# Both up-projections by seven block products in place of eight, in tiles of 768 tokens

**Profile.** One profiled execution on the slowest core, in us unless ns is written; L12 is line 12 of the kernel. 1 busy time (PEld: TensorE's weight loads), 2 busy tenths in 40 slices (PEclk: granted clock), 3 DMA queues, 4 the chain that ended last, 5 costly groups with the idle time before them and its releaser, 6 DMA issues.

```text
span 1073.9 us, 19103 instructions
## 1 busy us (share of the span) xinstructions
PE 998.6 (93%) x6812; PEld 880.5 (82%) x6813; DVE 475.4 (44%) x992; ACT 441.1 (41%) x782; POOL 302.5 (28%) x212
## 2 busy tenths in 40 slices
PE   4899999999954989999989899999999999999995
PEld 3666666667634989999889899999999999999995
DVE  6888888888853233344432342212212222222111
ACT  5877777777830244444544352112111121121110
POOL 4444543554332513555554430100100100100101
PEclk9999999999985999999999999999999999999998
DMA  4121323132503334544544621000000000000000
GB/s 172 65 98 56 129 78 120 65 131 77 210 23 125 133 119 164 202 175 162 179 165 185 257 102 31 30 1 30 30 1 30 29 0 29 29 0 1 30 1 29
DMA packets 36386, 93.75 MB, mean 87 GB/s; under 512 B 9263, under 2 KB 26436, under 8 KB 31740
## 3 DMA queue, kind: packets, MB, share of 16 engines
q1 hardware_dynamic: 23004, 54.41, 14.3%
q0 software_dynamic: 8160, 32.72, 8.6%
q10 hardware_dynamic: 5184, 6.10, 1.7%
HBM read 78.49 MB, written 14.72 MB: 87 GB/s over the span
## 4 chain that ended last, share of the span: by engine, by line
PE 60%; issue 3%; DVE 2%; DMA 2%; ACTq 1%; ACT 1%; POOL 0%; SPq 0%; DVEq 0%; POOLq 0%
PE bank L981 15%; PE bank L982 15%; PE bank L983 15%; PE bank L1106 5%; PE bank L1108 5%; PE bank L1107 4%; DVE weights_lo L1207 1%; PE bank L1041 1%; DMA rows<-token_rows,ordered_token 1%; DMA tile_y<-ordered_yT 1%; ACTq L935 1%; DVE h_lo L1219 0%; ACT h_hi L1150 0%; DVE x_lo L1213 0%; ACTq L1167 0%
## 5 line engine op out<-in xcount | busy, mean ns | idle before, releaser
L981 PE MATMUL bank<-tile_y_hi,weights_hi 128*128 128x384 f32 x576 | 194.5, 338 | 2.9 <-DVE tile_y_lo L1231 2.9
L982 PE MATMUL bank<-tile_y_lo,weights_hi 128*128 128x384 f32 x576 | 194.7, 338 | 0.0
L983 PE MATMUL bank<-tile_y_hi,weights_lo 128*128 128x384 f32 x576 | 194.3, 337 | 0.0
L1246 DVE TENSOR_TENSOR ab<-bank,a_sb 128x384 f32<-128x384 f32 x72 | 40.2, 558 | 301.7 <-ACT a_sb L1179 301.7
L1179 ACT COPY a_sb<-bank 128x384 f32<-128x384 f32 x72 | 34.5, 479 | 317.4 <-PE bank L983 317.4
L1423 POOL DMA_INDIRECT out<-out_sb,token_at x18 | 17.7, 984 | 396.4 <-DVE out_sb L1239 392.8
L486 ACT ACTIVATE exp<-scores,negmax_tau 128x576 f32<-128x576 f32 x144 | 103.3, 744 | 47.7 <-DVE negmax_tau L582 46.8
L582 DVE TENSOR_REDUCE negmax_tau<-scores 128x1 f32<-128x576 f32 x144 | 105.1, 755 | 21.9 <-PE scores L336 20.7
L275 POOL TENSOR_TENSOR qk_lo<-raw_qk,qk_hi 128x704 fp32r<-128x704 f32 (+2 forms) x45 | 74.8, 1664 | 138.8 <-ACT qk_hi L507 138.8
L981 PEld LDWEIGHTS bank<-tile_y_hi,weights_hi 128*128 128x128 f32 x576 | 108.6, 189 | 5.7 <-DVE tile_y_lo L1231 3.0
L982 PEld LDWEIGHTS bank<-tile_y_lo,weights_hi 128*128 128x128 f32 x576 | 108.6, 189 | 3.2
(11 more groups left out here) (182 smaller groups left out, 1959.2 us busy)
## 6 DMA issues: line engine op xcount, KB each, us to landing
weights_raw<-in_w SPq DMA_DIRECT2D x10, 2048.0 KB, 8.5
weights_raw<-in_w POOLq DMA_DIRECT2D x10, 2048.0 KB, 7.8
raw_qk<-in_qk SPq DMA_DIRECT2D x15, 1040.0 KB, 5.0
values<-in_vg SPq DMA_DIRECT2D x16, 392.0 KB, 3.1
tile_y<-ordered_yT SPq DMA_DIRECT2D x6, 768.0 KB, 5.2
token_rows<-work SPq DMA_DIRECT2D x16, 256.0 KB, 2.5
ordered_yT<-y ACTq DMA_DIRECT2D x7, 540.0 KB, 4.5
ordered_yT<-y ACTq DMA_DIRECT2D x2, 684.0 KB, 5.4
```

Of the source, the lines that this page charges most:

```text
L981: nc.tensor.matmul(out, wh, ah, start=first, stop=False)
L982: nc.tensor.matmul(out, wh, al, start=False, stop=False)
L983: return nc.tensor.matmul(out, wl, ah, start=False, stop=last)
L1246: nc.vector.tensor_tensor(g[f % 2][:, :], b_ps[f % 2], a_sb[f % 2][:, :], ALU.mult).then_inc(s_g, 1)
```

**Starting point.**

- time, median of 3 runs (lowest, highest): 1073.71 us (1073.11, 1073.82)
- time of the profiled execution: 1075.62 us
- span of the profiled execution: 1073.9 us
- PE busy: 998.6 us, 93% of the span
- DVE busy: 475.4 us, 44%
- ACT busy: 441.1 us, 41%
- POOL busy: 302.5 us, 28%
- matmuls of 384 columns in the last stage: 3 x 576
- matmuls of 512 columns in the last stage: 3 x 216

**Reference program.**

```python
def reference(...):
    x = attention(q, k, v, tau)                 # 4 x 8 heads of 576 x 64, then 2304 x 512
    x = mixture(x, w_gate, w1, w2)              # top-1 of 8 experts, 512 -> 1024 -> 512
    a = x @ w_a                                 # 2304 x 512 @ 512 x 1536
    b = x @ w_b                                 # 2304 x 512 @ 512 x 1536
    return (a * b @ w_out).astype(np.float32)   # 1536 -> 512
```

**Modification.** The tile is 768 tokens, in two halves, and the weights a and b of a chunk of 128 features form a 2 x 2 block matrix (two halves of the 512 inputs; a or b). Its product with the 2 x 2 blocks of the tile is made by a Strassen-Winograd scheme: seven block products (2 x 3 matmuls of 384 columns each) in place of eight. GpSimd makes the sums of tile blocks once for a tile and those of weight blocks for each chunk; both are split into high and low parts. The products go in turn to two PSUM banks; ScalarE copies two of them, and VectorE and GpSimd add them up. The raw weights of a chunk (768 KB) are loaded for each of 36 steps, and split anew. Six PSUM banks hold the output of a tile. The splits of the first tile are made in the last expert window. The loop over tiles is unrolled. The core of the diff:

```diff
-MT = 384
+MT = 768
+HT = MT // 2
 MS = MT // P
 MTILES = N // MT
 FC = F2 // P
+STEPS = MTILES * FC
+SUMS = 7
+OPERANDS = ((0, 0), (1, 1), (5, 5), (4, 3), (3, 4), (6, 2), (2, 6))
...
+        even_ps, odd_ps = bank[0][:, 0:HT], bank[1][:, 0:HT]
+        o_ps = [bank[2 + i] for i in range(MS)]
...
+        p1, u2, p5, u3 = (part(name, raw_at, 6656 + i * HT, P, HT) for i, name in
+                          enumerate(("product1", "sum2", "product5", "sum3")))
...
+        tile_parts = (yraw[:, 0:2, 0:HT], yraw[:, 2:4, 0:HT], yraw[:, 2:4, HT:MT],
+                      x_sum[0][:, :, :], x_sum[1][:, :, :], x_sum[0][:, :, :], x_sum[1][:, :, :])
+        sums_before = (0, 0, 0, 1, 2, 3, 4)
...
+                def load_chunk(q):
+                    if q < 2:
+                        sp.wait_ge(s_wlo1, 4 * E)
+                        sp.wait_ge(s_wlo2, 4 * E)
+                    else:
+                        sp.wait_ge(s_w3lo, 4 * (q - 2) + 3)
+                        sp.wait_ge(s_w3sum, 3 * (q - 1))
+                    sp.dma_start(w3_raw[q % 2][:, :], io["w3"][q % FC]).then_inc(s_w3[q % 2], 16)
+                def load_tile(t):
+                    sp.wait_ge(s_st, load(sp, T_NEEDED, t, 1, E * WMAX) * 16 + 16)
+                    if t:
+                        sp.wait_ge(s_tile_lo, SUMS * t)
+                        sp.wait_ge(s_ost, 16 * MS * (t - 1)) if t > 1 else None
+                    sp.dma_start(yraw[:, :, :], yT[:, :, t * MT:(t + 1) * MT]).then_inc(s_yraw, 16)
...
+                def product(q, j):
+                    n, b = q // FC, q // FC % 2
+                    x, w = OPERANDS[j]
+                    out = (even_ps, odd_ps)[j % 2]
+                    if j == 0:
+                        pe.wait_ge(s_w3lo, 4 * q + 1)
+                        if q % FC == 0:
+                            pe.wait_ge(s_tile_lo, SUMS * (n + 1))
+                        at_least(pe, s_add, 5 * q)
+                    elif j == 2:
+                        pe.wait_ge(s_w3lo, 4 * q + 4)
+                        pe.wait_ge(s_copy, 2 * q + 1)
+                    elif j == 5:
+                        pe.wait_ge(s_copy, 2 * q + 2)
+                    elif j >= 3:
+                        pe.wait_ge(s_add, 5 * q + (1, 2, 3, 3)[j - 3])
+                    for k in range(2):
+                        last = three(out, ab_hi[q % 2][:, w, k, :], ab_lo[q % 2][:, w, k, :], tile_hi[b][:, x, k, :],
+                                     tile_lo[b][:, x, k, :], k == 0, k == 1)
+                    last.then_inc(s_p, 1)
...
+                for q in range(STEPS):
+                    for j in range(SUMS):
+                        product(q, j)
+                    if q:
+                        down(q - 1)
+                down(STEPS - 1)
...
+                def tile_hi_unit(t, j):
+                    if j == 0:
+                        act.wait_ge(s_yraw, 16 * (t + 1))
+                    if sums_before[j]:
+                        act.wait_ge(s_xsum, 4 * t + sums_before[j])
+                    nc.scalar.copy(tile_hi[t % 2][:, j, :, :], tile_parts[j]).then_inc(s_tile_hi, 1)
+                def chunk_hi(q, k):
+                    if k == 0:
+                        act.wait_ge(s_w3[q % 2], 16 * (q // 2 + 1))
+                        at_least(act, s_p, SUMS * (q - 1))
+                    if k == 2 and q > 2:
+                        multiplied_out(act, q - 3)
+                    if k == 3:
+                        act.wait_ge(s_w3sum, 3 * (q + 1))
+                    hi, _, raw = chunk_parts(q)[k]
+                    nc.scalar.copy(hi, raw).then_inc(s_w3hi, 1)
...
+                        if final and f:
+                            tile_hi_unit(0, f - 1)
...
+                def copied(q, j, out, ps):
+                    act.wait_ge(s_p, SUMS * q + j)
+                    nc.scalar.copy(out[:, :], ps).then_inc(s_copy, 1)
+                def chunk(q):
+                    at_least(act, s_add, 5 * q)
+                    copied(q, 1, p1, even_ps)
+                    if q + 1 < STEPS:
+                        for k in range(3):
+                            chunk_hi(q + 1, k)
+                    at_least(act, s_b2, 2 * q)
+                    copied(q, 4, p5, odd_ps)
+                    if q + 1 < STEPS:
+                        chunk_hi(q + 1, 3)
+                    unit = tile_unit_at(q)
+                    if unit:
+                        if unit == (1, 0):
+                            act.wait_ge(s_st, windows_in_all(act) * 16 + 16)
+                        tile_hi_unit(*unit)
+                    act.wait_ge(s_g, q + 1)
+                    if q > 1:
+                        multiplied_out(act, q - 2)
+                    nc.scalar.copy(gh[q % 2][:, :], g[:, :]).then_inc(s_gh, 1)
...
+                def scaled(n, s):
+                    if s == 0:
+                        at_least(dve, s_ost, 16 * MS * n)
+                    dve.wait_ge(s_o, MS * n + s + 1)
+                    nc.vector.tensor_scalar(out_sb[:, s, :], o_ps[s][:, :], gate[:, n * MS + s:n * MS + s + 1], None,
+                                            ALU.mult).then_inc(s_os, 1)
...
+                def chunk(q):
+                    n, f = q // FC, q % FC
+                    dve.wait_ge(s_p, SUMS * q + 2)
+                    dve.wait_ge(s_copy, 2 * q + 1)
+                    nc.vector.tensor_tensor(a_sb[:, 0:HT], odd_ps, p1[:, :], ALU.add).then_inc(s_add, 1)
+                    dve.wait_ge(s_p, SUMS * q + 3)
+                    nc.vector.tensor_tensor(u2[:, :], even_ps, p1[:, :], ALU.add).then_inc(s_add, 1)
+                    if f == 1 and n:
+                        for s in range(3, MS):
+                            scaled(n - 1, s)
+                    if q + 1 < STEPS:
+                        for k in range(3):
+                            chunk_lo(q + 1, k)
+                    dve.wait_ge(s_p, SUMS * q + 5)
+                    dve.wait_ge(s_add, 5 * q + 2)
+                    nc.vector.tensor_tensor(u3[:, :], even_ps, u2[:, :], ALU.add).then_inc(s_add, 1)
+                    dve.wait_ge(s_p, SUMS * q + 6)
+                    dve.wait_ge(s_b2, 2 * q + 1)
+                    nc.vector.tensor_tensor(b_sb[:, 0:HT], odd_ps, b_sb[:, 0:HT], ALU.add).then_inc(s_add, 1)
+                    dve.wait_ge(s_p, SUMS * q + 7)
+                    dve.wait_ge(s_add, 5 * q + 3)
+                    nc.vector.tensor_tensor(a_sb[:, HT:MT], even_ps, u3[:, :], ALU.add).then_inc(s_add, 1)
+                    dve.wait_ge(s_add, 5 * q + 5)
+                    dve.wait_ge(s_b2, 2 * q + 2)
+                    nc.vector.tensor_tensor(g[:, :], a_sb[:, :], b_sb[:, :], ALU.mult).then_inc(s_g, 1)
+                    if q + 1 < STEPS:
+                        chunk_lo(q + 1, 3)
+                    dve.wait_ge(s_gh, q + 1)
+                    nc.vector.tensor_tensor(gl[q % 2][:, :], g[:, :], gh[q % 2][:, :].bitcast(F32),
+                                            ALU.subtract).then_inc(s_gl, 1)
+                    unit = tile_unit_at(q)
+                    if unit:
+                        tile_lo_unit(*unit)
+                    if f == 0 and n:
+                        for s in range(3):
+                            scaled(n - 1, s)
...
+                def tile_sum(t, j):
+                    a11, a12, a21, a22 = (yraw[:, k:k + 2, c:c + HT] for c in (0, HT) for k in (0, 2))
+                    if j == 0:
+                        pool.wait_ge(s_yraw, 16 * (t + 1))
+                        at_least(pool, s_tile_lo, SUMS * t)
+                    elif j >= 2:
+                        pool.wait_ge(s_tile_lo, SUMS * t + j + 2)
+                        pool.wait_ge(s_xsum, 4 * t + j)
+                    x, y, op = ((a11, a21, ALU.subtract), (a21, a22, ALU.add), (x_sum[1][:, :, :], a11, ALU.subtract),
+                                (a12, x_sum[0][:, :, :], ALU.subtract))[j]
+                    nc.gpsimd.tensor_tensor(x_sum[j % 2][:, :, :], x, y, op).then_inc(s_xsum, 1)
...
+                def chunk_sums(q):
+                    raw, sums = w3_raw[q % 2], w3_sum[q % 2]
+                    quarter = lambda c: raw[:, c:c + 256].rearrange("p (k f) -> p k f", k=2)
+                    pool.wait_ge(s_w3[q % 2], 16 * (q // 2 + 1))
+                    at_least(pool, s_w3lo, 4 * (q - 1))
+                    b12_b22 = raw[:, 512:1024].rearrange("p (s k f) -> p s k f", s=2, k=2)
+                    b11_b12 = raw[:, 0:512].rearrange("p (s k f) -> p s k f", s=2, k=2)
+                    b11_b12 = bass.AP(b11_b12.tensor, b11_b12.offset, [list(b11_b12.ap[0]), [512, 2], [P, 2], [1, P]])
+                    nc.gpsimd.tensor_tensor(sums[:, 0:2, :, :], b12_b22, b11_b12, ALU.subtract).then_inc(s_w3sum, 1)
+                    pool.wait_ge(s_w3sum, 3 * q + 1)
+                    nc.gpsimd.tensor_tensor(sums[:, 2, :, :], quarter(768), sums[:, 0, :, :], ALU.subtract
+                                            ).then_inc(s_w3sum, 1)
...
```

(132 more changed lines are left out.)

174 lines of the change are left out of this document (52 added, 122 removed).

**After the run.** The kernel now needs 1.5% less time.

The changed kernel took 1059.28 us (median of four runs, 1057.07 to 1060.51) against 1073.41 us before (median of four, 1072.66 to 1073.82). It is faster: by 14 us, a quotient of 0.9868, going by the medians, and by 16.5 us going by the ratio estimated from all runs, 0.9846, whose 95% interval (0.9812 to 0.9881) takes in the other. The profiled execution has a span of 1056.7 us, 17.2 us under that of before.

The account below looks back on a forecast made before the run. The prediction took the number of TensorE matmuls to set the last stage's time: 1073.7 - 37.8 + 3 (u3) + 4.5 (output scalings) + 2 (expert window) + 1 (stores), about 1046 us, with 1037 to 1058 in 8 cases of 10.

Parts of the forecast that it names:

- Main cause of the gain: Last stage, TensorE: six of 48 matmuls of 384 columns gone in each of 36 steps, 216 x 0.175 = 37.8 us saved.
- I allow 3 us over all steps: Last stage: u3, which releases the seventh product, stands behind three weight subtractions with nearly no slack; 3 us lost.
- It fits: Each 11.4 us step: VectorE's some 9.7 us and GpSimd's 2.4 plus 1.8 us of new work fit beside TensorE's matmuls.
- The two behind the three output scalings: Last stage: three output scalings, some 744 ns each, precede u3 twice, costing 2.2 us each time; 4.5 us in the sum.
- The price of these sums: GpSimd, each step of the last stage: 1024 elements of sums were put at 2.4 us.
- about 5 us lost and 2.9 saved: Last expert window: tile splits wait for GpSimd's sums behind four weight splits of 2.46 us; net 2 us added.
- The wait of 2.9 us at the stage's start: Start of the last stage: TensorE's one wait of note before the change, 2.9 us, counted as saved.
- The tail: End of the kernel: six stores in place of three end 1 us later.
- The way to a slower kernel that the prediction names: Bank hand-offs and VectorE's queue stretch every step by over 1.05 us; at 1.3 us each, 1083 us; chance of slower 0.04.

**Why the prediction was right in direction and short in size.**

The forecast was 1046 us with a range of 1037 to 1058; the time was 1059.28 us, 1.3 us above the range (0.9846 of the 1073.7 us that the forecast started from would be 1057.2 us, just inside it). That the kernel would be faster, and by what, was right; two terms of what it costs were too small, and one was not in the sum.

- Main cause of the gain, right: six of 48 matmuls a step are gone, 216 in all, at 0.1746 us each, 37.7 us (forecast 37.8). With the first product made twice in each step, so that eight products are back in the new structure, the last stage took 460.8 us instead of 430.4, and waits and low clock fell by 7.0 us at the same time: together 37.4 us.
- The step that failed is the term "I allow 3 us over all steps" for the sum u3, which VectorE makes from the fifth product; it frees the bank of the seventh product and stands behind three weight subtractions. I had put VectorE at 9.7 of 11.4 us a step and concluded "It fits". On average it does, with room to spare (8.6 us of 12.0, and 7.3 of 11.4 in an ordinary step); in single steps it doesn't, as the subtractions take longer while GpSimd makes weight sums. The waits for u3 were 12.3 us in nine steps, where 3 + 4.5 = 7.5 were in the sum. The two behind the three output scalings took 1.6 us each, 3.2 (forecast 4.5). The other seven took 9.1 us (forecast 3): in these seven steps GpSimd's weight sums ran for 1.7 to 3.2 us between u2, the sum before, and u3 (for 0.04 us at most in the others), and two subtractions took up to 3.27 us instead of 1.02. With the weight sums shrunk to 8 elements, and VectorE's queue unchanged, the seven waits were gone and the stage took 416.1 us instead of 430.4. With u3 put ahead of the subtractions alone, all nine waits for u3 were gone, but 5.6 us of waits came up at other hand-offs of VectorE, and the stage took 421.2 us.
- What I missed there is when GpSimd runs. In 29 of 36 steps its weight sums were over, to 0.2 us, when VectorE's subtractions began. It came late where six indirect stores (771 to 779 us) or the sums of the next tile stood ahead of the weight sums, and in the second step, which follows the first without a down projection between them. The price of these sums was too low as well: 1771 + 1000 + 784 ns a step, 3.6 us, where I had 2.4.
- The clock was not in the sum. TensorE was at 2.4 GHz (granted clock 1.00) ahead of the waits; behind the two longest waits, of 2.3 and 2.4 us, the granted clock fell to a mean of 0.66 over 5 us. Low clock cost 4.4 us in the stage (1.8 before), 3 to 3.4 of it behind these two waits. With the weight sums thin it was 0.5 us. The Trainium skill, in "TensorE: Matmul & The Clock Gate", Part 1, names two levels of the clock, 1.2 and 2.4 GHz; the trace agrees, as 512-column matmuls behind the wait started 0.427 us apart, against 0.228 us elsewhere.
- The last expert window: about 5 us lost and 2.9 saved were in the sum, and in the profile the stage started 3.5 us later. With GpSimd's sums of the first tile made on 4 of 384 columns the window took 32.3 us in place of 36.6, so about 4.3 us were lost there; the size was about right, though profiles of the same window code spread from 35.3 to 39.6 us. The path was right in part: the sum that ScalarE waited for 3.4 us for stood behind four weight splits, as forecast, but also for 4.8 us behind the first chunk's weight sums, which the forecast did not have there. The wait of 2.9 us at the stage's start was gone, as forecast. The window was 1.6 us longer than before; the remaining 1.8 us of the late start lie ahead of it, and their cause stays open.
- The tail grew by 1.6 us (forecast 1).
- Added up from the profiles: -37.7 + 14.3 (waits) + 2.6 (clock) - 1.5 (remainder) + 3.5 (start) + 1.6 (tail) = -17.2 us, against the -27 us forecast; by the medians it was -14 us. The 3 us between the two come from which executions were profiled: that of before took 1075.62 us, 2.2 above its median, and that of the changed kernel 1058.38 us, 0.9 below its own.
- The way to a slower kernel that the prediction names, every step stretched by over 1.05 us, did not come about: waits and clock add 16.9 us in 36 steps, 0.47 us each. (The 1083 us it gave for 1.3 us a step left out its own 3 us for the window and the tail.)

**What to carry to other kernels.**

Taking matmuls away from a stage that TensorE bounds pays their full price, but the additions and splits that replace them come with hand-offs. When only two banks alternate, look at what stands ahead of the operation that frees a bank, and move it behind; here that alone shortened the stage by 9.2 of 430.4 us, though the subtractions then ran beside GpSimd in most steps and took longer. Price VectorE's SBUF operations by the steps in which GpSimd runs beside them, not by the mean (two subtractions took 1.02 us in an ordinary step and 3.27 us in the worst), and follow where GpSimd's queue puts its work after stores and other rare items. The gain of fewer products was 37.7 us, and more than half of it was given back.

**What the hardware showed that was not expected.**

- A VectorE subtraction of 512 elements with both inputs in SBUF takes 687 ns on average with the weight sums thin and 816 ns with them whole, but the average hides two cases: a pair of 512 and 256 elements took 1.02 us in an ordinary step and up to 3.27 us beside GpSimd's sums. Additions with one input from PSUM took 555 to 558 ns on average in either kernel. That is how the Trainium skill puts it in "Advanced Engine Details and Errata", GPSIMD Details: GpSimd shares a read and a write interface with VectorE, in conflict with VectorE's operations that have two SBUF inputs; the durations here agree.
- GpSimd's operation on 8 elements took 435 ns on average, against 784 ns for 256: shrinking it removes less than its elements suggest.
- A wait of TensorE of 2.25 us, which ended at 783.6 us, was followed by a stretch at half clock (matmuls of 512 columns 0.427 us apart from 785.0 to 788.0 us) that cost 1.5 us more, so it was dearer than its own length.
